# The last three tile places stored from buffers of their own, ahead of the fourth last, and the second product in halves of its hidden values

## The chip, the cores and the metric

The kernel runs on one core of a Trainium2 chip. The metric is the device time of one execution in microseconds (us). Three executions of the kernel before took 1458.82, 1462.7 and 1459.35 us; their median is 1459.35.

## The reference, cut to what matters

An attention layer gives 4608 tokens of 512 numbers each. Two layers of experts follow, and the change lies in them. Each layer picks one of 8 experts for every token and sends the token through that expert's two products (512 to 1024 and 1024 to 512, with a relu between):

```
logits = x @ w_gate (+ a bias in the first layer)
e_idx = np.argmax(logits, axis=1)
for e in range(E):                      # E = 8
    mask = e_idx == e
    h = np.maximum(x[mask] @ w1[e], 0.0)
    out[mask] = gate_w[mask, None] * (h @ w2[e])
```

In the second layer the rows are also multiplied by a sigmoid gate of the chosen expert. The gates are the softmax probability of the chosen expert. Everything is in 32-bit floats.

## The kernel before, in words

**Tiles and places.** The tokens of one expert are gathered into tiles of 128 rows. With 8 experts, a layer needs between 36 and 43 tiles, depending on the data, so the program is written out for 43 places per layer (TILES), 86 in all. A place n has the layer and index `place_of(n)`. The first 36 places of a layer are always used (`sure(n)`); for each of the other seven every engine loads a flag from the table `used` and branches: in the `If` it does the tile's work, in the `Else` it only raises the semaphores that this work would have raised. In this run each layer uses 40 places: 0 to 39 and 43 to 82. The places 83, 84 and 85 are empty.

**The work of a place.** POOL (GpSimd) gathers 128 token rows into one of five buffers `xin` (line 636). PE transposes them (x_transposed, L1657); ACT rounds them to the high part xh (L840) and DVE takes the low part xl (L1030), since each product is made of three matmuls of rounded parts: high x high, high x low, low x high. `first_product` makes 2 halves x 4 chunks x 3 matmuls (L1705, L1706, L1707) into two banks. ACT and DVE apply the relu, each to one half (L844, L1337), PE transposes the hidden values in two halves of four chunks (L1750), ACT writes the high part hh of each half (L855, semaphore s_hh) and DVE the low part hl of each half (L1350, semaphore s_hl). `second_product` makes 8 chunks x 3 matmuls into one bank (L1717 hh with the high weights, L1718 hh with the low weights, L1719 hl with the high weights). DVE scales the rows by their gate into one of three buffers `ys` (scale_y, L1343, semaphore s_y), and POOL stores the rows to their tokens' places with an indirect DMA (store_y, L643). In an empty place all row numbers lie beyond the bound, so the store is issued and moves no row.

**The order on each engine** is written out by hand, as one loop over the places with a lag: at step n PE makes the first product of place n, the transposes of x of place n+1, the second product of place n-1 (`second_of`), and the transposes of the hidden values of place n. So the first product of the next tile covers the time in which hh and hl of a tile are made; at the last used tile, 82, there is no next one. At step n DVE does the relu half of place n (L1337; in the `Else` it raises s_rb, L1402), scale_y of place n-1 (in the `Else` it raises s_y, L1432), and the low part of the hidden values of place n.

**The weights** of two experts lie in `wts`, and a register (`place_in[n]`) says which of the two a tile reads, so the addresses of the matmuls of both products are made at run time. In the trace PE's queue shows, ahead of such a matmul, a register operation (FUSED_REGOPS) and a check of the address (SEQ_ASSERT), under the matmul's own line. L1739 and L1740 are the waits ahead of the second product, L1747 those ahead of the two halves of the transposes of the hidden values. At the start of a step, L1786 to L1792 load the registers of the place.

**The end.** In the second layer POOL's loop stores place n, fetches token numbers and gathers a later place; behind place 80 only stores are left, the last three for places 83, 84 and 85. Each waits for s_y. Then POOL waits until all stores have landed (L697), and all engines meet at the end of the program (L99).

Of the kernel before, what the change touches and what calls it, by code (L numbers as in the profile page):

```python
# [32 lines left out]
XG = 5  # L33
NXO = 3
NY = 3
# [9 lines left out]
GROUPS = -(-TILES // G)  # L45
NI = 8
ALIGN = 64
STRIPE, PHASE = 2048, 704
# [42 lines left out]
def build(nc, q, k, v, w_phi, modality, w_gate1, bias1, w1a, w2a, w_gate2, w_out2, w1b, w2b, const, out):  # L91
# [7 lines left out]
    with ctx:  # L99
# [180 lines left out]
        s_xlast = [sem(f"s_xlast{n}") for n in range(NXO)]  # L280
        s_lgc = sem("s_lgc")

        s_tx, s_xh, s_xl, s_x2 = sem("s_tx"), sem("s_xh"), sem("s_xl"), sem("s_x2")
# [28 lines left out]
        def loaded(i):  # L312

            return 16 * (12 * (i // 3 + 1) - (8 if i % 3 == 0 else 0))

        def stored_before(slots, n):
# [113 lines left out]
        def _(eng):  # L430
# [209 lines left out]
            def store_y(n):  # L640
                L, t = place_of(n)
                eng.wait_ge(s_y, n + 1)
                eng.indirect_dma_start(x_dram if L == 0 else out,  # L643
                                       bass.IndirectOffsetOnAxis(ap=pair2[:, n, 0:1], axis=0),
                                       ys[n % NY][:, :], None, bounds_check=N - 1, oob_is_err=False
                                       ).then_inc(s_out[n % NY], 16)

# [42 lines left out]
            for n in range(TILES, 2 * TILES):  # L690
                store_y(n)
                if n + XG + 3 < 2 * TILES:
                    ids(n + XG + 3)
                if n + XG < 2 * TILES:
                    gather(n + XG)
            for r, value in enumerate(stored_before(NY, 2 * TILES)):
                eng.wait_ge(s_out[r], value)  # L697


# [223 lines left out]
        def _(eng):  # L923
# [415 lines left out]
            def scale_y(n):  # L1339
                eng.wait_ge(s_tile, n + 2)  # L1340
                if n >= NY:
                    eng.wait_ge(s_out[n % NY], 16 * (n // NY))
                eng.tensor_scalar(ys[n % NY][:, :], b_y[:, :], pair2[:, n, 1:2].bitcast(f32), None, ALU.mult  # L1343
                                  ).then_inc(s_y, 1)

# [15 lines left out]
            for n in range(2 * TILES + 3):  # L1361
# [33 lines left out]
                elif now:  # L1395
# [4 lines left out]
                    with eng.Else():  # L1400
                        eng.wait_ge(s_rb, n)
                        eng.sem_inc(s_rb, 1)  # L1402
                        if n == SURE + G:
                            eng.tensor_copy(idx2[:, n:n + G], inval[:, n:n + G]).then_inc(s_idx3, 1)
                            low_x(n + 1)
                            eng.wait_ge(s_xl, n + 2)
                            eng.sem_inc(s_x2, 1)
                        elif not last_of(n):
                            eng.wait_ge(s_xl, n + 1)
                            eng.sem_inc(s_xl, 1)  # L1410
# [64 lines left out]
        def _(eng):  # L1475
# [235 lines left out]

            def second_product(p_):

                for c in range(FC):
                    at = DC * F + c * D
                    wh, wl = (wts[:, bass.ds(p_, 1), s_, at:at + D] for s_ in range(2))
                    eng.matmul(b_y[:, :], hh[:, c, :], wh, start=c == 0, stop=False)  # L1717
                    eng.matmul(b_y[:, :], hh[:, c, :], wl, start=False, stop=False)  # L1718
                    last = eng.matmul(b_y[:, :], hl[:, c, :], wh, start=False, stop=c == FC - 1)  # L1719
                last.then_inc(s_tile, 1)  # L1720
# [12 lines left out]
            def second_of(n):  # L1733
                eng.wait_ge(s_hl, 2 * n + 2)
                if n:
# [3 lines left out]
                eng.wait_ge(s_low[PPS - 1], need_of[n])  # L1739
                eng.sem_inc(s_pe, 1)  # L1740
                second_product(place_in[n])

# [136 lines left out]
```

## Time and profile before

| | before |
|---|---|
| median of three executions | 1459.35 us |
| the profiled execution's own time | 1466.2 us |
| its span, first to last instruction | 1464.3 us |
| PE busy | 1417.5 us, 97% |
| DVE busy | 773.5 us, 53% |
| ACT busy | 588.5 us, 40% |
| POOL busy | 521.1 us, 36% |
| mean granted clock of PE | 0.987 of 2.4 GHz |

The profile is one execution. Its span is what the rows are counted in, from 0 at the first instruction to 1464.3 us at the last; the execution's own time has 1.9 us around that. PE is the matmul engine and PEld its weight load, which runs beside it. A name with a q (PEldq, DVEq, POOLq) is the queue that feeds an engine: waits, branches and register work are done there and are not counted as busy. The queue of PE can be ahead of its matmuls. "Idle before" is the time in which an engine stood still ahead of an instruction, with what released it.

### The profile page before, as it was taken

What the parts mean: (1) busy time and instruction counts of PE and PEld (TensorE: products, weight loads), DVE (VectorE), ACT (ScalarE), POOL (GpSimd) and SP (SyncE); (2) the same over time, 40 slices, a digit from 0 to 9 for tenths busy, and PEclk for the clock granted to TensorE, in tenths of its full rate; (3) what the DMA queues carried; (4) which work ended last, traced back from release to release, by engine and by line L of the source; (5) the groups of instructions that cost most, each with busy time, mean ns of one, the idle gap of its engine ahead of it and who ended that gap; (6) DMA issues with size and microseconds to landing.
All of it is one profiled execution on the core that took longest, in us unless ns stands there. A gap on an engine that the chain in (4) does not pass through costs nothing. (4 is left out here: it accounts for less than half of the span.)

```text
span 1464.3 us, 35053 instructions
## 1 busy us (share of the span) xinstructions
PE 1417.5 (97%) x10894; PEld 1221.9 (83%) x10894; DVE 773.5 (53%) x1412; ACT 588.5 (40%) x1026; POOL 521.1 (36%) x573
## 2 busy tenths in 40 slices
PE   7999999999899999999999999789999999999996
PEld 6999999999778888888888888568888888888884
DVE  4888888898955233253433234556223355335331
ACT  5788878887323121142322123313112233223220
POOL 3445554546542232242333234333222233223221
PEclk9999999999999999999999999899999999999998
DMA  6544444458244111132421112344112343233210
GB/s 135 121 106 111 106 106 107 111 130 220 82 173 147 42 42 41 38 90 92 147 50 37 38 44 100 84 145 152 52 44 86 109 159 131 100 123 127 69 43 28
DMA packets 180854, 141.65 MB, mean 97 GB/s; under 512 B 131131, under 2 KB 149947, under 8 KB 180160
## 3 DMA queue, kind: packets, MB, share of 16 engines
q1 hardware_dynamic: 156976, 92.43, 21.8%
q0 software_dynamic: 19936, 46.42, 10.6%
q8 instruction: 120, 1.97, 0.6%
q10 hardware_dynamic: 3760, 0.33, 0.2%
q14 instruction: 62, 0.51, 0.1%
HBM read 105.92 MB, written 32.67 MB: 95 GB/s over the span
## 5 line engine op out<-in xcount | busy, mean ns | idle before, releaser
L1705 PE MATMUL bank<-wts,xh 128*128 (+1 forms) x640 | 258.6, 404 | 10.3 <-issue 7.2
L855 ACT ACTIVATE hh<-bank 128x512 fp32r<-128x512 f32 x160 | 87.0, 595 | 440.5 <-PE bank L1750 433.1
L1717 PE MATMUL bank<-wts,hh 128*128 (+1 forms) x640 | 259.1, 405 | 2.4 <-DVE hl L1350 2.1
L1706 PE MATMUL bank<-wts,xh 128*128 (+1 forms) x640 | 251.8, 393 | 1.8 <-issue 1.8
L1707 PE MATMUL bank<-wts,xl 128*128 (+1 forms) x640 | 252.6, 395 | 0.8 <-issue 0.8
L1719 PE MATMUL bank<-wts,hl 128*128 (+1 forms) x640 | 251.8, 393 | 0.0
L1718 PE MATMUL bank<-wts,hh 128*128 (+1 forms) x640 | 250.8, 392 | 0.0
L1343 DVE TENSOR_SCALAR ys<-bank,pair 128x512 f32<-128x512 f32 x80 | 60.0, 750 | 283.8 <-PE bank L1719 282.7
L1337 DVE TENSOR_SCALAR hid<-bank 128x512 f32<-128x512 f32 x80 | 55.1, 689 | 202.0 <-PE bank L1707 184.8
L643 POOL DMA_INDIRECT x_tokens<-ys,pair x43 | 43.7, 1016 | 331.9 <-DVE ys L1343 319.4
L643 POOL DMA_INDIRECT out<-ys,pair x43 | 43.6, 1014 | 322.8 <-DVE ys L1343 301.5
L1705 PEld LDWEIGHTS bank<-wts,xh 128*128 128x128 f32 x640 | 121.2, 189 | 35.5 <-issue 12.3
L1706 PEld LDWEIGHTS bank<-wts,xh 128*128 128x128 f32 x640 | 121.3, 190 | 26.8 <-issue 3.2
L1707 PEld LDWEIGHTS bank<-wts,xl 128*128 128x128 f32 x640 | 121.0, 189 | 27.1 <-issue 1.1
L1719 PEld LDWEIGHTS bank<-wts,hl 128*128 128x128 f32 x640 | 121.1, 189 | 26.8
L1717 PEld LDWEIGHTS bank<-wts,hh 128*128 128x128 f32 x640 | 121.3, 190 | 25.8 <-issue 3.1
L1718 PEld LDWEIGHTS bank<-wts,hh 128*128 128x128 f32 x640 | 121.5, 190 | 23.5
L1350 DVE TENSOR_TENSOR hl<-bank,hh 128x512 fp32r<-128x512 f32 x160 | 103.1, 685 | 57.0 <-ACT hh L855 55.4
L934 DVE TENSOR_TENSOR wts<-raw,wts 128x2048 f32 x48 | 107.8, 2288 | 34.9 <-ACT wts L711 26.3
L840 ACT ACTIVATE xh<-bank 128x512 fp32r<-128x512 f32 x82 | 49.0, 598 | 179.4 <-PE bank L1657 162.9
L636 POOL DMA_INDIRECT xin<-x_tokens,pair x83 | 110.1, 1327 | 26.2 <-issue 25.0
L844 ACT ACTIVATE hid<-bank 128x512 f32<-128x512 f32 x80 | 47.5, 594 | 135.3 <-PE bank L1707 108.1
(290 smaller groups left out, 2527.3 us busy)
## 6 DMA issues: line engine op xcount, KB each, us to landing
raw<-in_moe_w SPq DMA_DIRECT2D x52, 1024.0 KB, 9.0
ks<-in_k SPq DMA_DIRECT2D x64, 128.0 KB, 3.0
qs<-in_q SPq DMA_DIRECT2D x64, 128.0 KB, 3.8
vs<-in_v SPq DMA_DIRECT2D x64, 128.0 KB
x_tokens<-xo SPq DMA_DIRECT2D x32, 256.0 KB, 2.7
wts<-raw POOLq DMA_DIRECT2D x4, 1024.0 KB
xin<-x_tokens,pair POOLq DMA_INDIRECT x86
bins<-pair,idx POOLq DMA_INDIRECT x83
```

Source lines behind the costliest of these rows:

```text
L636: eng.indirect_dma_start(xin[n % XG][:, :], None, x_dram, bass.IndirectOffsetOnAxis(ap=pair2[:, n, 0:1], axis=0)).then_inc(s_xin[n % XG], 16)
L643: eng.indirect_dma_start(x_dram if L == 0 else out, bass.IndirectOffsetOnAxis(ap=pair2[:, n, 0:1], axis=0), ys[n % NY][:, :], None, bounds ...
L855: eng.activation(hh[:, half * 4:half * 4 + 4, :].rearrange("p a n -> p (a n)"), src[:, :], ACT.Copy).then_inc(s_hh, 1)
L934: eng.tensor_tensor(wts[:, bass.ds(g % 2, 1), 1, cols], raw[:, i, :].unsqueeze(1), wts[:, bass.ds(g % 2, 1), 0, cols].bitcast(f32), ALU.su ...
L1343: eng.tensor_scalar(ys[n % NY][:, :], b_y[:, :], pair2[:, n, 1:2].bitcast(f32), None, ALU.mult).then_inc(s_y, 1)
L1350: eng.tensor_tensor(hl[:, part, :].rearrange("p a n -> p (a n)"), src[:, :], hh[:, part, :].rearrange("p a n -> p (a n)").bitcast(f32), AL ...
L1705: eng.matmul(dst[:, :], xh[:, c, :], wh, start=c == 0, stop=False)
L1706: eng.matmul(dst[:, :], xh[:, c, :], wl, start=False, stop=False)
L1707: last = eng.matmul(dst[:, :], xl[:, c, :], wh, start=False, stop=c == DC - 1)
L1717: eng.matmul(b_y[:, :], hh[:, c, :], wh, start=c == 0, stop=False)
L1718: eng.matmul(b_y[:, :], hh[:, c, :], wl, start=False, stop=False)
L1719: last = eng.matmul(b_y[:, :], hl[:, c, :], wh, start=False, stop=c == FC - 1)
```

## The change

It has two parts.

1. The stores of the last three places (LAST = 3; places 83, 84, 85). If such a place is used, scale_y writes its result not to `ys` but to the `xin` buffer of that place, whose tokens have been transposed by then, waits for its own write and raises a new semaphore, s_end, by one. If place 83, 84 or 85 is empty, DVE raises s_end by 3, 2 or 1 in the `Else` of the relu half, next to L1402. store_y of these places waits for the place's gather and for s_end instead of s_y. POOL issues them in the order 83, 84, 85 and only then 82; before it was 82, 83, 84, 85. They raise s_yend, which POOL waits for at the end together with the three semaphores of `ys`.
2. second_product runs over two halves of the hidden values. In each half come the eight matmuls with hh (four chunks, high and low weights), then the four with hl. A wait for the part that is read stands ahead of each of these four groups: hh first half, hl first half, hh second half, hl second half. Before, one wait for both halves of hl stood ahead of the whole product, and a chunk's three matmuls stood together. This holds for all places.

```diff
+LAST = 3
+        s_end, s_yend = sem("s_end"), sem("s_yend")
+        def last_ones(n):
+            return n - (2 * TILES - LAST)
             def store_y(n):
                 L, t = place_of(n)
-                eng.wait_ge(s_y, n + 1)
+                src, done = ys[n % NY], s_out[n % NY]
+                if last_ones(n) >= 0:
+                    eng.wait_ge(s_xin[n % XG], 16 * (n // XG + 1))
+                    eng.wait_ge(s_end, last_ones(n) + 1)
+                    src, done = xin[n % XG], s_yend
+                else:
+                    eng.wait_ge(s_y, n + 1)
                 eng.indirect_dma_start(x_dram if L == 0 else out,
                                        bass.IndirectOffsetOnAxis(ap=pair2[:, n, 0:1], axis=0),
-                                       ys[n % NY][:, :], None, bounds_check=N - 1, oob_is_err=False
-                                       ).then_inc(s_out[n % NY], 16)
+                                       src[:, :], None, bounds_check=N - 1, oob_is_err=False
+                                       ).then_inc(done, 16)
...
             for n in range(TILES, 2 * TILES):
-                store_y(n)
+                if last_ones(n) < -1:
+                    store_y(n)
...
-            for r, value in enumerate(stored_before(NY, 2 * TILES)):
+            for n in range(2 * TILES - LAST, 2 * TILES):
+                store_y(n)
+            store_y(2 * TILES - LAST - 1)
+            for r, value in enumerate(stored_before(NY, 2 * TILES - LAST)):
                 eng.wait_ge(s_out[r], value)
+            eng.wait_ge(s_yend, 16 * LAST)
...
             def scale_y(n):
                 eng.wait_ge(s_tile, n + 2)
-                if n >= NY:
+                dst = ys[n % NY]
+                if last_ones(n) >= 0:
+                    dst = xin[n % XG]
+                    eng.wait_ge(s_tx, n + 1)
+                elif n >= NY:
                     eng.wait_ge(s_out[n % NY], 16 * (n // NY))
-                eng.tensor_scalar(ys[n % NY][:, :], b_y[:, :], pair2[:, n, 1:2].bitcast(f32), None, ALU.mult
-                                  ).then_inc(s_y, 1)
+                scaled = eng.tensor_scalar(dst[:, :], b_y[:, :], pair2[:, n, 1:2].bitcast(f32), None, ALU.mult)
+                scaled.then_inc(s_y, 1)
+                if last_ones(n) >= 0:
+                    eng.wait_ge(s_y, n + 1)
+                    eng.sem_inc(s_end, 1)
...
                         eng.sem_inc(s_rb, 1)
+                        if last_ones(n) >= 0:
+                            eng.sem_inc(s_end, 2 * TILES - n)
...
-            def second_product(p_):
-
-                for c in range(FC):
-                    at = DC * F + c * D
-                    wh, wl = (wts[:, bass.ds(p_, 1), s_, at:at + D] for s_ in range(2))
-                    eng.matmul(b_y[:, :], hh[:, c, :], wh, start=c == 0, stop=False)
-                    eng.matmul(b_y[:, :], hh[:, c, :], wl, start=False, stop=False)
-                    last = eng.matmul(b_y[:, :], hl[:, c, :], wh, start=False, stop=c == FC - 1)
+            def second_product(p_, n):
+
+                for half in range(2):
+                    for m, (h_, ready) in enumerate(((hh, s_hh), (hl, s_hl))):
+                        eng.wait_ge(ready, 2 * n + half + 1)
+                        if half == 0 and m == 0:
+                            eng.sem_inc(s_pe, 1)
+                        for c in range(half * FC // 2, (half + 1) * FC // 2):
+                            at = DC * F + c * D
+                            for s_ in range(2 - m):
+                                last = eng.matmul(b_y[:, :], h_[:, c, :], wts[:, bass.ds(p_, 1), s_, at:at + D],
+                                                  start=c + m + s_ == 0, stop=c + m == FC)
                 last.then_inc(s_tile, 1)
...
             def second_of(n):
-                eng.wait_ge(s_hl, 2 * n + 2)
                 if n:
                     eng.wait_ge(s_y, n)
                 else:
                     eng.wait_ge(s_read1, B)
                 eng.wait_ge(s_low[PPS - 1], need_of[n])
-                eng.sem_inc(s_pe, 1)
-                second_product(place_in[n])
+                second_product(place_in[n], n)
```

## Rows read from the trace of the kernel before

**Rows 1.** The page: PE's busy time, and L1717 among the costliest groups.
```profile
PE 1417.5 (97%) x10894; PEld 1221.9 (83%) x10894; DVE 773.5 (53%) x1412; ACT 588.5 (40%) x1026; POOL 521.1 (36%) x573
...
L1717 PE MATMUL bank<-wts,hh 128*128 (+1 forms) x640 | 259.1, 405 | 2.4 <-DVE hl L1350 2.1
```

**Rows 2.** The timeline, POOL and DVE at the end: start, us, what.
```profile
1443.17 1.02 POOL L643 DMA_INDIRECT out<-ys,pair  x1 [9.99 <-DVE ys L1343]
...
1451.89 0.75 DVE L1343 TENSOR_SCALAR ys<-bank,pair 128x512 f32<-128x512 f32 x1 [7.94 <-PE bank L1719]
...
1453.47 1.00 POOL L643 DMA_INDIRECT out<-ys,pair  x1 [9.28 <-DVE ys L1343]
...
1457.73 0.98 POOL L643 DMA_INDIRECT out<-ys,pair  x1 [1.36 <-DVEq L1432]
1459.02 0.98 POOL L643 DMA_INDIRECT out<-ys,pair  x1 [0.30 <-issue]
```

**Rows 3.** L697 and L99, queues: duration ns min/median/max, first and last start us.
```profile
L697 POOLq EVENT_SEMAPHORE  x1: 2804/2804/2804, 1458.3 to 1458.3; - x1
...
L99 DVEq DRAIN  x1: 17/17/17, 1457.8 to 1457.8; - x1
...
L99 POOLq DRAIN  x1: 2766/2766/2766, 1461.3 to 1461.3; - x1
```

**Rows 4.** L1402 on VectorE's queue, from 1441 us on.
```profile
L1402 DVEq EVENT_SEMAPHORE  x3: 21/21/21, 1444.8 to 1456.6; - x3
```

**Rows 5.** Stretches near the landing: us, busy of engines, PEclk, DMA share, GB/s.
```profile
1454.80:1456.20 1.40, 0.00 (x0) 0.00 (x0) 0.00 (x0) 0.00 (x0) 0.82 (x1) 0.53 0.32 116
1456.20:1456.70 0.50, 0.00 (x0) 0.00 (x0) 0.00 (x0) 0.00 (x0) 0.17 (x1) 0.50 0.00 0
1456.70:1457.10 0.40, 0.00 (x0) 0.00 (x0) 0.00 (x0) 0.00 (x0) 0.00 (x0) 0.50 0.09 1
```

**Rows 6.** L855 by its line; then the timeline of the last two second products.
```profile
L855 ACT ACTIVATE hh<-bank x2: 592/594/597, 1442.0 to 1442.5; 128x512 fp32r<-128x512 f32 x2
...
1435.81 0.48 PE L1717 MATMUL bank<-wts,hh 128*128 x1
...
1436.12 0.40 PE L1718 MATMUL bank<-wts,hh 128*128 x1
...
1441.16 0.39 PE L1719 MATMUL bank<-wts,hl 128*128 x1
...
1442.03 1.08 ACT L855 ACTIVATE hh<-bank 128x512 fp32r<-128x512 f32 x2 [5.33 <-PE bank L1750]
1442.65 1.29 DVE L1350 TENSOR_TENSOR hl<-bank,hh 128x512 fp32r<-128x512 f32 x2 [0.32 <-ACT hh L855]
...
1444.54 0.70 PE L1717 MATMUL bank<-wts,hh 128*128 x1 [2.12 <-DVE hl L1350]
...
1451.46 0.39 PE L1719 MATMUL bank<-wts,hl 128*128 x1
```

**Rows 7.** The stretch behind the stall: us, busy of engines, PEclk, DMA share, GB/s.
```profile
1444.70:1448.00 3.30, 3.30 (x8) 2.63 (x9) 0.00 (x0) 0.00 (x0) 0.00 (x0) 0.50 0.21 79
```

**Rows 8.** The timeline of PE at two other gaps, and the stretch behind one.
```profile
944.61 0.79 PE L1705 MATMUL bank<-wts,xh 128*128 x1 [5.44 <-issue]
...
955.36 0.49 PE L1705 MATMUL bank<-wts,xh 128*128 x1 [0.99 <-issue]
...
955.00:959.00 4.00, 3.64 (x16) 2.95 (x16) 3.53 (x17) 0.59 (x2) 2.95 (x3) 1.00 0.03 3
```

**Rows 9.** L1747, PE's queue, in an ordinary tile and near the layer's end.
```profile
L1747 PEldq EVENT_SEMAPHORE  x2: 51/51/51, 1191.4 to 1192.4; - x2
...
L1747 PEldq EVENT_SEMAPHORE  x2: 51/51/51, 924.6 to 924.7; - x2
```

**Rows 10.** L1717, L1718 and L1719 in one second product, 1433 to 1442 us.
```profile
L1717 PEldq SEQ_ASSERT  x8: 18/18/18, 1434.4 to 1438.0; - x8
...
L1718 PEldq FUSED_REGOPS  x8: 46/46/46, 1434.7 to 1438.3; - x8
...
L1719 PEldq SEQ_ASSERT  x8: 18/18/18, 1434.8 to 1438.4; - x8
L1719 PEld LDWEIGHTS bank<-wts,hl x8: 187/188/188, 1436.1 to 1440.9; 128*128 128x128 f32 x8
```

## The prediction

> **What bounds the kernel now.** I read the page first: PE is busy for 97% of the span, and in the list of costliest groups with the idle time ahead of each, the second product (L1717) stood idle for 2.4 us in 80 tiles, 2.1 of them for the low part of the hidden values, L1350 [rows 1]. It is one stall, at the last tile; elsewhere the first product of the next tile lies between a tile's hidden values and its second product. So time is to be had only where PE stands still, where it runs slowly, and behind its last matmul. The timeline of the end shows the last: 1453.47 is the store of place 82, the last place used, right behind its scaling; two of the three stores that follow for places 83 to 85, which hold no token, are shown with it, 1457.73 behind a wait for VectorE's queue at L1432, and 1459.02 [rows 2]. The wait of L697 for the landings ends at 1458.3 + 2.8 = 1461.1, POOL drains for 2.8 us and the program ends at 1464.3 [rows 3]. From the last matmul's end (1451.46 + 0.39 = 1451.85) [rows 6] to the end are 12.5 us without PE.
>
> **The stores.** Three empty stores go ahead of the store of place 82, and each counts in full. They wait for s_end now. VectorE skips place 83 and raises s_end by three behind L1402, which first ran at 1444.8 [rows 4]; POOL is free since 1444.2, when its store of place 81 ended. From release to the start of a store go 0.83 us (scaling ends 1452.64, store 1453.47), and two stores in a row stand 1.29 apart [rows 2], so they take POOL from 1445.7 to 1449.3. Behind them only place 82's store is queued, and its result is there at 1449.8 (below). They cost nothing, with 0.5 us to spare; without that cover each tenth that they are late is a tenth at the end. Late next is the landing of place 82's own store, issued at 1453.47: its packets fall between 1454.8 and 1456.2, with a last stir up to 1457.1 [rows 5] that can be its last packets or the first of place 83's. So the last landing comes 1461.1 - 1457.1 = 4.0 to 1461.1 - 1456.2 = 4.9 us earlier against the last product. I take **-4.0**, the reading in which that last stir is place 82's own. VectorE's queue has to be done too: it drained at 1457.8 [rows 3], moves with the last product (2.9 earlier, below), and is then ahead of POOL's drain. One more semaphore is waited for at the end: **+0.1**, by the waits below.
> The Trainium skill (DMA: Bandwidth & Descriptors, Anatomy of one DMA) gives such a transfer 2.0 us plus its bytes at 436 GB/s, an estimate of 2.6 us for these 262 kB, against up to 3.6 in the rows; by it the landing would be near 1456.1 and this term -5.0.
>
> **The last second product.** It starts at 1444.54 now, when hl is whole (1442.65 + 1.29 = 1443.94), so 0.60 us from release to matmul [rows 6]. After the change it needs the first half of hh, there at 1442.03 + 0.59 = 1442.62, and with the same 0.60 starts at 1443.22: **-1.3**. Its other waits are over in time: hl's first half at about 1443.3 against a use eight matmuls (1.8 us) after the start, the second halves at 1443.1 and 1443.9 against uses past 1445.9.
> Then the clock. The last product took 1444.54 to 1451.85, 7.31 us; the one before 1435.81 to 1441.16 + 0.39 = 1441.55, 5.74 us [rows 6]. The granted clock is 0.50, the 1.2 GHz level, from 1444.7 to 1448.0 [rows 7], and PE had stood still for 2.12 us before it. The gap that remains, 1442.42 to 1443.22, is 0.8 us. A gap of 0.99 us is followed by the full 2.4 GHz [rows 8], and 0.8 lies nearer to that than to 2.12. So **-1.6** (bounds -1.6 and 0), and place 82 is scaled by 1452.64 - 2.9 = 1449.8.
>
> **What the halves cost in all tiles.** The matmuls stay 24, some 0.23 us apart, and are only reordered; except at the last tile the hidden values have long been ready. Added are three waits per product in PE's queue. Two waits with little between them stand 0.1 apart (L1747 at 924.6 and 924.7) [rows 9]; I take 0.11 each, 0.33 per product, or 0 where a wait rides on the next instruction. The queue is ahead of the array: the check of the first L1717 ran at 1434.4, its matmul at 1435.8, the last L1719's at 1438.4, its weights at 1440.9 [rows 6, 10]. In an ordinary tile it then stands still because it is too far ahead: the two waits of L1747 are 1.0 apart there (1191.4, 1192.4) [rows 9], and there are two such stretches per tile, so some 1.2 us or more of slack cover 0.33. The cover is gone only where register loads and branches for places that may be unused fill the queue: at the change of layer, where it runs straight from the products of places 38 and 39 to the idle of 5.44 us released by issue [rows 8], 2 x 0.33; and in the last four tiles, where of 4 x 0.33 the lead of 1.4 hides all but some 0.1. Together **+0.7**; bounds 0, and 2.2 for all of some seven products near both ends.
> A second cost no row shows. In a group of three matmuls the first two have a register operation and a check, the third (L1719) only a check: from L1717's check to L1719's are 0.4 us for two, the group takes (1438.4 - 1434.8) / 7 = 0.51, so L1719 takes 0.1 where the others take 0.2 [rows 10]. It shares its address with the first. In the new order other matmuls lie between, and if the address is made anew, each product takes 8 x 0.1 = 0.8 us more. I take 0, since the address kept today survives the matmul between and nothing overwrites the place's register; the other end is a rival.
>
> **Sum:** -4.0 + 0.1 - 1.3 - 1.6 + 0.7 = -6.1 us. The span goes from 1464.3 to 1458.2, the profiled execution from 1466.2 to 1460.1. It lies 6.9 above the median of the three runs; the sum is a tail of fixed length, so the median goes from 1459.35 to **1453.2**. About 0.3%, 4.4 us, is what a measurement of this kernel can tell from no change.
>
> **Rivals.**
> *The clock falls all the same.* For: no row has a gap of just this size behind the same work. The Trainium skill (TensorE: Matmul & The Clock Gate, A second HAM failure mode) says that short idles between groups of matmuls can bring the clock down again and again, which speaks against splitting a product; the full clock behind 0.99 us doesn't bear it out here. Price 1.6: 1454.8.
> *PE's queue becomes the bound near both layer ends,* if addresses are made anew: 0.8 + 0.33 = 1.1 us per product. The slack of ordinary tiles just covers it; the last three products of the first layer lose some 2.8, the last four tiles 4.5 less about 1.5 of lead, 3.0. -6.8 + 5.8 = -1.0: 1458.3. Against: today's shared address.
> *Each wait opens a gap in the array* (the slower side). Place: the three boundaries inside each of 80 products, 240 in all. A product's first two matmuls start 0.31 apart (1435.81, 1436.12), later ones 0.23 [rows 6]; if every wait did so, 240 x 0.085 = 20.4, and -6.8 + 20.4 gives 1473. It decides from 6.8 / 240 = 0.028 us per wait. Against: the queue is over a microsecond ahead, and the first matmul's lag can come from the transposes before it.
> *The stores don't get ahead,* since s_end or a gather of places 83 to 85 comes late: then -1.3 - 1.6 + 0.7 = -2.2 is left, 1457.1. Against: L1402 at 1444.8.
>
> **How the numbers follow.** Forecast 0.68, clock 0.10, queue 0.12, gaps 0.06, stores 0.04. The forecast's own terms reach from -7.8 (1451.5) to -4.6 (1454.7). The range, 1451.0 to 1458.4, adds half a microsecond of the runs' spread below and takes in the clock, stores and queue cases above. Faster by over 0.3% (under 1455.0): 0.68 and half of the clock case, 0.73. Within: its other half, queue and stores, 0.21. Slower: 0.06.
>
> **What would show it.** Right: three stores between 1445 and 1450 and one behind the last scaling; L1717's idle down to 0.8 us, with matmuls of 0.39 after it; the landing wait over 3.2 us before the end; ordinary tiles as far apart as before. Wrong: half clock behind the last transposes; register operations on the low-part line; tiles further apart in mid-layer; the gap at the change of layer grown by microseconds.

## The result, and the profile after

The changed kernel takes **1454.22 us** (median of 10 runs, 1453.12 to 1456.18); the kernel before, measured beside it, takes 1460.64 (10 runs, 1457.94 to 1462.7). The ratio is 0.9958, with a 95% interval of 0.9949 to 0.9967: 6.1 us less by the ratio, 6.4 by the medians. 1453.2 was predicted, 6.1 less than the 1459.35 of the three runs known then.

The profiled execution of after took 1453.15 us (span 1451.3), one of the shortest of its ten; that of before took 1466.2, longer than all its ten timed runs. The pair of profiles differs by 13.0 us, twice what the runs do. So the two are compared by sections, from one scaling to the next, and not by their ends. The page of after first:

```profile
PE 1413.2 (97%) x10894; PEld 1221.0 (84%) x10894; DVE 773.6 (53%) x1412; ACT 588.8 (41%) x1026; POOL 525.0 (36%) x573
...
L1748 PE MATMUL bank<-wts,hh 128*128 (+1 forms) x1280 | 327.3, 398 | 1.1 <-ACT hh L872 0.9
...
L1748 PE MATMUL bank<-wts,hl 128*128 (+1 forms) x640 | 172.6, 392 | 0.0
```

The matmuls are as many as before, and the one stall of the second product is down from 2.4 us behind VectorE's hl [rows 1] to 1.1, of which 0.9 behind ScalarE's hh. The timeline of the last two places (L1364 scales, L872 and L1374 make hh and hl, L655 stores, L1748 is the second product):

```profile
1436.38 0.75 DVE L1364 TENSOR_SCALAR ys<-bank,pair 128x512 f32<-128x512 f32 x1 [4.17 <-PE bank L1748]
1436.81 1.08 ACT L872 ACTIVATE hh<-bank 128x512 fp32r<-128x512 f32 x2 [5.33 <-PE bank L1778]
1437.44 1.29 DVE L1374 TENSOR_TENSOR hl<-bank,hh 128x512 fp32r<-128x512 f32 x2 [0.32 <-ACT hh L872]
1437.96 1.02 POOL L655 DMA_INDIRECT out<-ys,pair  x1 [9.99 <-DVE ys L1364]
...
1438.12 2.13 PE L1748 MATMUL bank<-wts,hh 128*128 x8 [0.90 <-ACT hh L872]
...
1440.59 1.00 POOL L655 DMA_INDIRECT out<-xin,pair  x1 [1.62 <-DVEq L1428]
...
1443.19 0.99 POOL L655 DMA_INDIRECT out<-xin,pair  x1 [0.30 <-issue]
1443.91 0.75 DVE L1364 TENSOR_SCALAR ys<-bank,pair 128x512 f32<-128x512 f32 x1 [5.18 <-PE bank L1748]
1445.45 0.98 POOL L655 DMA_INDIRECT out<-ys,pair  x1 [1.27 <-DMA out<-xin,pair]
```

Against [rows 2, 6] one sees three things. The product starts at 1438.12 while VectorE still works on hl (until 1437.44 + 1.29 = 1438.73): 0.6 us before the end of hl, where before it started 0.6 behind it. The three stores out of xin (1440.59, 1441.89, 1443.19) lie under the product. And the store of place 82 (1445.45) comes right behind its scaling, as the last. The view puts its wait down to a landing, but it waits for s_y alone: it stands 0.79 us behind the scaling's end (1444.66), as in e1 below (0.80), where that landing had been over a microsecond earlier. Then the granted clock (PEclk) behind the stall, and the wait, drains and s_end on the queues:

```profile
1437.90:1444.00 6.10, 5.75 (x24) 4.50 (x24) 0.92 (x3) 0.00 (x0) 3.81 (x4) 1.00 0.13 43
```

```profile
L714 POOLq EVENT_SEMAPHORE  x1: 2781/2781/2781, 1445.3 to 1445.3; - x1
...
L100 POOLq DRAIN  x1: 2766/2766/2766, 1448.3 to 1448.3; - x1
L100 PEldq DRAIN  x1: 8/8/8, 1449.5 to 1449.5; - x1
L100 DVEq DRAIN  x1: 17/17/17, 1449.9 to 1449.9; - x1
...
L1428 DVEq EVENT_SEMAPHORE  x3: 21/21/21, 1439.7 to 1448.7; - x3
```

The clock is 1.00, full speed, where it was 0.50 in the profile of before [rows 7]. The last landing is there at 1445.3 + 2.8 = 1448.1, so 2.6 us behind the issue; POOL drains for the same 2.77 us as before [rows 3], and that ends the program at 1451.3, with VectorE's and TensorE's queues done 1.4 and 1.8 us earlier. Places 83 to 85 are empty in this run, so what the new path costs when one of them holds tokens is not measured.

Two lengths serve the experiments too. **The last product** is the distance between the last two scalings, 1451.89 - 1441.59 = 10.30 us before and 1443.91 - 1436.38 = 7.53 after. Before's last scaling but one:

```profile
1441.59 0.75 DVE L1343 TENSOR_SCALAR ys<-bank,pair 128x512 f32<-128x512 f32 x1 [4.17 <-PE bank L1719]
```

**The tail** is the time from the start of the last scaling to the end, 1464.34 - 1451.89 = 12.45 before and 1451.30 - 1443.91 = 7.39 after (spans to the hundredth). That is -2.8 and -5.1, together -7.8. The 35 tiles in the middle of layer 2 take 430.23 us before and 430.27 after. The other 5.2 of the 13.0 lie elsewhere. 0.6 lie ahead of the first scaling (403.31 and 402.69), where before ran at half clock for 3.4 us from 383.1 on and after didn't. 1.5 lie between the first two scalings, at full clock in both; before's TensorE stood still there for 1.05 us behind ScalarE's yt (L1768). And 3.1 lie at the change of layer (91.6 and 88.5), which the change does touch; the experiments below find nothing of it there.

### The profile page after: what moved, and what is told of

It is laid out like the page before. It is cut to its first block and busy times, and to the rows that moved or that the text cites. A ratio compares the mean times of both kernels' runs of the same rounds, so it can differ in the third digit from the quotient of the medians.

```text
span 1451.3 us, 35060 instructions
## 1 busy us (share of the span) xinstructions
PE 1413.2 (97%) x10894; PEld 1221.0 (84%) x10894; DVE 773.6 (53%) x1412; ACT 588.8 (41%) x1026; POOL 525.0 (36%) x573
## 5 line engine op out<-in xcount | busy, mean ns | idle before, releaser
L1748 PE MATMUL bank<-wts,hh 128*128 (+1 forms) x1280 | 327.3, 398 | 1.1 <-ACT hh L872 0.9
L1748 PEld LDWEIGHTS bank<-wts,hh 128*128 128x128 f32 x1280 | 235.7, 189 | 47.7 <-issue 1.6
L872 ACT ACTIVATE hh<-bank 128x512 fp32r<-128x512 f32 x160 | 87.0, 595 | 445.4 <-PE bank L1778 445.4
L1364 DVE TENSOR_SCALAR ys<-bank,pair 128x512 f32<-128x512 f32 x80 | 60.0, 750 | 284.6 <-PE bank L1748 284.6
L1748 PE MATMUL bank<-wts,hl 128*128 (+1 forms) x640 | 172.6, 392 | 0.0
L655 POOL DMA_INDIRECT x_tokens<-ys,pair x43 | 43.8, 1019 | 326.1 <-DVE ys L1364 312.2
L655 POOL DMA_INDIRECT out<-ys,pair x40 | 40.7, 1016 | 312.0 <-DVE ys L1364 292.0
L1748 PEld LDWEIGHTS bank<-wts,hl 128*128 128x128 f32 x640 | 120.7, 189 | 26.6
L1374 DVE TENSOR_TENSOR hl<-bank,hh 128x512 fp32r<-128x512 f32 x160 | 103.0, 686 | 55.2 <-ACT hh L872 55.2
L642 POOL DMA_INDIRECT xin<-x_tokens,pair x83 | 113.6, 1369 | 26.1 <-issue 25.0
L631 POOL DMA_INDIRECT pair<-bins,rowi x80 | 78.4, 980 | 35.5 <-issue 24.2
L728 ACT ACTIVATE wts<-raw 128x2048 f32 x48 | 89.3, 1913 | 4.0 <-issue 3.5
```

Of the source, the lines that this page charges most:

```text
L631: eng.indirect_dma_start(pair2[:, n, :], None, bins[L], bass.IndirectOffsetOnAxis(ap=rowi[L][:, t:t + 1], axis=0)).then_inc(s_id[k % NI], 16)
L642: eng.indirect_dma_start(xin[n % XG][:, :], None, x_dram, bass.IndirectOffsetOnAxis(ap=pair2[:, n, 0:1], axis=0)).then_inc(s_xin[n % XG], 16)
L655: eng.indirect_dma_start(x_dram if L == 0 else out, bass.IndirectOffsetOnAxis(ap=pair2[:, n, 0:1], axis=0), src[:, :], None, bounds_check= ...
L728: eng.activation(wts[:, bass.ds(g % 2, 1), 0, i * PIECE:(i + 1) * PIECE], raw[:, i, :].unsqueeze(1), ACT.Copy).then_inc(s_round, 1)
L872: eng.activation(hh[:, half * 4:half * 4 + 4, :].rearrange("p a n -> p (a n)"), src[:, :], ACT.Copy).then_inc(s_hh, 1)
L1364: scaled = eng.tensor_scalar(dst[:, :], b_y[:, :], pair2[:, n, 1:2].bitcast(f32), None, ALU.mult)
```

## The experiments

All experiments but the changed kernel itself stand on a common base: five register loads (turn, need, until and sets) are written so that the program states the bounds of the value. This puts one more check behind each of these loads in the queues (the expectations speak of four such loads; it is five). The first two runs measure what that does by itself, with before's and after's code; all others are compared with these two. The edit:

```diff
-                    eng.load(need_reg[n % 2], need[L][0:1, t:t + 1])
-                    need_of[n] = eng.snap(need_reg[n % 2])
+                    need_of[n] = eng.value_load(need[L][0:1, t:t + 1], min_val=0, max_val=2 * E)
```

**c_before** (before with bounded loads), expected:

> The kernel before, with four register loads bounded (one more check in the queue behind 83 loads on PE and 80 each on ACT and DVE), as base for the others. Both theories: within 1 us of the kernel before, ratio 0.9993 to 1.0007, if the checks ride in idle queues; if PE's queue is the bound near both layer ends, up to 8 x 0.1 = 0.8 us more.

**c_after** (after with bounded loads), expected:

> The changed kernel with the same four bounded loads. Against c_before: -6.1 us (ratio 0.9958), as the change without the bounds. The profile of after shows terms of -5.0 (stores) and -2.8 (halves) in one execution, -7.8 in sum. Theory A (those terms hold in every execution, and something gives back 1 to 2 us elsewhere) expects its tail again: 7.4 us from the start of the last scaling to the end, and a last second product 7.5 us behind the one before, with the idle spread elsewhere larger than in c_before. Theory B (the half clock in the last product comes only in some executions of the kernel before) expects the same tail in c_after and nothing lost elsewhere.

**e1_stores_only** (c_after with before's second product and its wait for all of hl), expected:

> Only the stores moved; second product as before. Prediction's term: -4.0 + 0.1 = -3.9 us against c_before (ratio 0.9973). By the profile of after, where place 82's store landed 2.6 us behind its issue: -5.0 (0.9966). If the empty stores didn't matter: 0. From the start of the last scaling to the end: 8.5 us by the first, 7.4 by the second, 12.4 by the third.

```diff
             def second_of(n):
+                eng.wait_ge(s_hl, 2 * n + 2)
...
-                second_product(place_in[n], n)
+                eng.sem_inc(s_pe, 1)
+                second_product(place_in[n])
```

**e2_halves_only** (c_before with after's second_product and second_of, the stores as before), expected:

> Only the second product in halves; stores as before. Prediction's terms: -1.3 - 1.6 + 0.7 = -2.2 us against c_before (0.9985). By the profile of after (checks carry the waits, no cost): -2.8 (0.9981). Theory B (half clock only in some executions): between -1.2 and -2.8, by how often c_before has it. Waits that open gaps in the array: slower by up to 20 us.

**e3_halves_last** (c_after with the product by halves from place 82 on, of which 82 alone is used, and whole at all others), expected:

> c_after, but the second product goes by halves only at places 82 to 85; at all others it is whole, behind one wait for both halves of hl, as before. The prediction's +0.7 us for the waits in PE's queue: 0.7 us faster than c_after (up to 2.2). The profile of after (the three waits ride on address checks, a product's 24 checks span 4.0 to 4.2 us in both kernels, the address is not made anew): same time as c_after, within 0.1%, and the same time between tiles, 12.29 us in mid second layer and 13.57 in the first.

```diff
             def second_of(n):
+                halves = n >= 2 * TILES - LAST - 1
+                if not halves:
+                    eng.wait_ge(s_hl, 2 * n + 2)
...
-                second_product(place_in[n], n)
+                if halves:
+                    second_product(place_in[n], n)
+                else:
+                    eng.sem_inc(s_pe, 1)
+                    whole_product(place_in[n])
```

**e4_waits_own** (c_after with an instruction of its own in TensorE's queue at each of the three added waits), expected:

> c_after with a queue instruction of its own (an increment of an unused semaphore) at each of the three inner waits, 0.15 us each, 0.45 us per product. The prediction's picture of the queue (slack over 1 us in ordinary tiles, none at the change of layer and little in the last four tiles): +0.9 us at the change of layer and +0.5 at the end, 1 to 2 us in all, nothing in ordinary tiles. If the array were tied to the queue everywhere: +36 us.

```diff
                         eng.wait_ge(ready, 2 * n + half + 1)
-                        if half == 0 and m == 0:
-                            eng.sem_inc(s_pe, 1)
+                        eng.sem_inc(s_pe, 1)
```

**e5_waits_twelve** (the same with four at each, twelve per product), expected:

> c_after with four such queue instructions at each inner wait, 12 in all, 1.8 us per product. The slack read from the rows of an ordinary tile is 1.2 us between L1747's waits and the load, and some 0.4 within the product, 1.6 to 2 us in all. So ordinary tiles are at the edge: between 0 and 0.6 us each (0 to 40 us in sum) and near both layer ends 1.8 us for each of about eight products, less 1.5: +13. Expected +13 to +50. A queue with no effect: 0.

**e7_start_hl2** (c_after, but the product of place 82 starts when all of hl is there), expected:

> c_after, but the product of place 82 starts only when both halves of hl are there, as before the change; the order of its matmuls stays the new one. From last scaling but one to last scaling: 8.7 us at full clock, 10.3 if half clock follows the stall of 2.1 us, against 7.6 in c_after. Theory A (a stall of 2.1 us always brings half clock): 10.3, +2.7 us against c_after. Theory B (it does so only in some executions; the profile of c_before had none): +1.1 in most, the mean +1.1 to +2.

```diff
             def second_of(n):
+                if n == 2 * TILES - LAST - 1:
+                    eng.wait_ge(s_hl, 2 * n + 2)
```

**e6_start_hl1** (the same with 2 * n + 1: the first half of hl), **c_before_b** (c_before once more) and **e8_hold** (below), expected:

> The after kernel with the bounded loads, except that the second product of place 82 starts only when the first half of hl is there (all of hh and half of hl), where after starts it on the first half of hh. The stall ahead of it is then about 1.6 us, between the 0.8 of after and the 2.1 of before. Theory (the earlier start is worth its own length, and no less stall does anything more unless the clock falls): the last two scalings stand 8.0 to 8.4 us apart (7.6 in after, 8.7 in e7), and the time lies 0.4 to 0.8 us above the after kernel. Rival (a stall of 1.6 us already lets the clock fall): 9.6 us or more between the last two scalings, and 1.6 us on the time.

> The before kernel with the bounded loads once more, one look, to see how often the clock falls behind the stall of 2.1 us ahead of the last product. Theory (the level depends on where the stall falls in the clock's own schedule, so it comes in some executions only; 1 of 4 profiles so far): full clock is the likelier, and the last two scalings stand 8.7 us apart. Rival (the first profile's fall was the rule for this kernel): 1.2 GHz behind the stall and 10.3 us.

> The after kernel with the bounded loads, and two waits added: behind the scaling of place 82 on VectorE, and behind its second product on TensorE, each queue now waits until store 82 has landed before it goes into the branches of the empty places. Asked: why the last of store 82's sixteen parts lands at 2.60 us in the profile of after, where no instruction fetch lies across it, and at 3.3 to 4.1 us wherever a fetch of 0.9 to 1.3 us begins 1.3 to 1.7 us behind its issue. Theory (the fetch is that of VectorE or TensorE, going into the skip branches, and it holds one queue up): the fetch moves behind the landing, and store 82 lands 2.6 us behind its issue. Rival (the fetch is GpSimd's own, or the late part has another cause): the fetch stays at 1.3 us and the landing at 3.4. By both the span does not gain: VectorE's last branches took about 5.5 us behind the last scaling and now begin some 2.5 us later, so the tail from the last scaling grows from 8.1 to between 8.5 and 11 us, and the time is 1 to 3 us above the after kernel with bounded loads (1456.2).

In e8 this stands in VectorE's loop, and the same wait behind second_of(n - 1) in TensorE's:

```diff
                     with eng.If(use[n - 1] != 0):
                         scale_y(n - 1)
+                        if n == 2 * TILES - LAST:
+                            eng.wait_ge(s_out[(n - 1) % NY], 16 * ((n - 1) // NY + 1))
```

Measured (ratio to the runs of before beside it, with its 95% interval; the two lengths and the stall ahead of the last product from the profile of each):

| kernel | median us | ratio | last product | tail | stall | clock behind it |
|---|---|---|---|---|---|---|
| before | 1460.64 | 1 | 10.30 | 12.45 | 2.12 | half |
| after | 1454.22 | 0.9958 [0.9949, 0.9967] | 7.53 | 7.39 | 0.90 | full |
| c_before | 1461.38 | 1.0010 [1.0000, 1.0021] | 8.71 | 12.98 | 2.12 | full |
| c_before_b | 1461.71, one run | | 8.71 | 12.99 | 2.12 | full |
| c_after | 1456.16 | 0.9962 [0.9949, 0.9976] | 7.60 | 8.18 | 1.0 | full |
| e1_stores_only | 1458.31 | 0.9976 [0.9966, 0.9986] | 8.78 | 8.25 | 2.11 | full |
| e2_halves_only | 1461.61 | 0.9996 [0.9980, 1.0011] | 7.60 | 12.99 | 0.99 | full |
| e3_halves_last | 1456.24 | 0.9980 [0.9966, 0.9995] | 7.52 | 8.23 | 0.9 | full |
| e4_waits_own | 1458.56 | 0.9990 [0.9981, 0.9999] | 7.80 | 8.87 | 1.2 | full |
| e5_waits_twelve | 1476.78 | 1.0119 [1.0102, 1.0136] | 9.98 | 8.94 | 2.48 | full |
| e7_start_hl2 | 1458.22 | 0.9985 [0.9976, 0.9995] | 8.72 | 8.40 | 2.11 | full |
| e6_start_hl1 | 1456.66 | 0.9967 [0.9944, 0.9990] | 8.12 | 8.19 | 1.52 | full |
| e8_hold | 1460.41 | 0.9998 [0.9989, 1.0007] | 7.60 | 12.00 | 1.0 | full |

The experiments' medians come from three groups of runs (c_before, c_after, e1, e2; e3, e4, e5, e7; e8, e6, c_before_b), and before itself had 1461.4, 1460.0 and 1461.2 in them; medians are compared within a group only, and across groups the ratios are. The two lengths repeat far better than the times do: c_before and c_before_b agree in both to 0.01 us. Most kernels' runs spread by 2 to 5 us, and the profiles show where: the first scaling comes between 402.4 and 405.7 us, though no edit touches what lies before it, and the change of layer takes 88.5 (after) to 91.6 (before), and on the common base 89.3 to 90.4 (e5 aside), with whole products and with halves alike.

**The base.** The bounded loads cost 0.1% in before's code by the ratio, with an interval that touches 1.0000, and nothing by the medians. The step from c_before to c_after is 0.9962 - 1.0010 = -0.5% by the ratios and 5.2 us by the medians; the real change is -0.42%, 6.1 us. So the base carries the change whole. It isn't neutral in the tail, though: c_before's is 12.98 where before's is 12.45, since VectorE's queue lets the store of place 84 go 4.8 us behind that of place 82, and 4.3 in before. Of c_after's two expectations, B came true for the last product (nothing given back elsewhere, full clock in c_before), but the tail of 7.4 did not come again: it is 8.18.

**Stores against halves.** With the stores alone the tail falls from 12.98 to 8.25 and the last product stays (8.71, 8.78); with the halves alone the last product falls from 8.71 to 7.60 and the tail stays (12.98, 12.99). Both at once give 7.60 and 8.18. The parts simply add: -4.7 and -1.1, against -5.9 for both. In the timed runs the stores are plain (e1 against c_before: -0.34%, 5 us, by the ratios, and 3.1 us by the medians). The halves alone are not: e2 stands 0.14% below c_before by the ratios and 0.2 us above it by the medians. It is a gain of 1.1 us that the profile resolves and the timed runs don't.
The end of e2 on POOL's timeline shows what the halves can't reach:

```profile
1448.73 1.00 POOL L641 DMA_INDIRECT out<-ys,pair  x1 [6.58 <-DVE ys L1339]
1450.54 0.99 POOL L641 DMA_INDIRECT out<-ys,pair  x1 [0.81 <-DVEq L1428]
1453.54 0.98 POOL L641 DMA_INDIRECT out<-ys,pair  x1 [2.00 <-DVEq L1428]
1454.83 0.98 POOL L641 DMA_INDIRECT out<-ys,pair  x1 [0.30 <-issue]
```

Place 82's store is issued at 1448.73 and the last empty one 6.1 us later, because VectorE needs until then to get through its branches for places 83 and 84 (L1428). Nothing of it depends on how fast the product was.

**The waits in TensorE's queue.** e3 has the three waits at one used place instead of at 80 products, and the timed runs show no gain: its ratio, 0.9980, is no lower than c_after's 0.9962, and the intervals overlap. The sections are sharper. Its 35 tiles in mid-layer take 430.27 us, c_after's 430.27, c_before's 430.24; the next two tiles 24.57 in all three. The change of layer takes 89.3 to 90.4 in the five profiles on this base that have halves there (mean 89.9) and 89.7 to 89.9 in the four that don't (mean 89.8). So the waits cost nothing to 0.1 us where +0.7 was expected. The queue shows why. In the product of place 81 in after:

```profile
L1748 PEldq SEQ_ASSERT  x24: 18/18/18, 1429.1 to 1433.2; - x24
L1748 PEldq FUSED_REGOPS  x17: 46/46/151, 1428.9 to 1432.7; - x17
L1748 PEld LDWEIGHTS bank<-wts,hh x16: 187/188/192, 1430.6 to 1434.8; 128*128 128x128 f32 x16
```

There are 24 checks and 17 register operations for 24 matmuls, as many as before (9 with L1717, 8 with L1718, none with L1719), and no event instruction on this line. So the waits have no instruction of their own; that they ride as conditions on those that were there is the reading that is left. The check of the first matmul is 1.5 us ahead of its weights. e4 and e5 give the waits instructions of their own, and then the queue bites. Two scalings in mid-layer 2, after and then e5:

```profile
1153.63 0.75 DVE L1364 TENSOR_SCALAR ys<-bank,pair 128x512 f32<-128x512 f32 x1 [4.17 <-PE bank L1748]
1165.93 0.75 DVE L1364 TENSOR_SCALAR ys<-bank,pair 128x512 f32<-128x512 f32 x1 [4.17 <-PE bank L1748]
```

```profile
1162.42 0.75 DVE L1360 TENSOR_SCALAR ys<-bank,pair 128x512 f32<-128x512 f32 x1 [4.17 <-PE bank L1744]
1174.94 0.75 DVE L1360 TENSOR_SCALAR ys<-bank,pair 128x512 f32<-128x512 f32 x1 [4.17 <-PE bank L1744]
...
1441.13 0.75 DVE L1360 TENSOR_SCALAR ys<-bank,pair 128x512 f32<-128x512 f32 x1 [4.21 <-PE bank L1744]
1455.45 0.75 DVE L1360 TENSOR_SCALAR ys<-bank,pair 128x512 f32<-128x512 f32 x1 [4.28 <-PE bank L1744]
```

12.30 us per tile have become 12.52 with twelve instructions, and 14.32 near the end, where branches and loads for places that may be unused fill the queue too. By sections e5 loses against c_after 9.1 us in 35 tiles, 3.4 at the change of layer, 4.0 in the next two tiles, 2.4 in the last product and 0.8 in the tail, and nothing in layer 1 (its 35 ordinary tiles 477.36 against 477.50). In all it is 20.5 us above e3, its neighbour in the same group, inside the 13 to 50 expected. e4, with three instructions, loses nothing in mid-layer (430.27), 1.0 in the next two tiles and 0.2 in the last product. The 0.9 expected for it at the change of layer isn't to be seen (90.1, within the 89.3 to 90.4 of the others). The cover named in the prediction is there in mid-layer for three instructions and gone for twelve, and near the end three are already too many. They would have cost some 1.2 us there, if they had been instructions. (e4's timed runs lie 2.3 us above e3's; of the rest 0.6 is its tail, where a landing came late, as shown below.)

**The start and the clock.** e7 gives back the early start alone: the last product is 8.72, like c_before's 8.71. e6 starts on the first half of hl and lies between, at 8.12. The line of the stall in c_before, e6 and e7 (idle and releaser in brackets):

```profile
1440.74 0.50 PE L1713 MATMUL bank<-wts,hh 128*128 x1 [2.12 <-DVE hl L1346]
```

```profile
1440.64 2.11 PE L1744 MATMUL bank<-wts,hh 128*128 x8 [1.52 <-DVE hl L1370]
```

```profile
1440.87 1.42 PE L1744 MATMUL bank<-wts,hh 128*128 x5 [2.11 <-ACTq L932]
```

The timed runs agree in order: e7 lies 2.0 us above e3, where 1.1 to 2 was expected against c_after, and e6's ratio is 0.0005 above c_after's, 0.7 us. The stalls are 2.12, 1.52 and 2.11 us, against 1.0 in c_after, and the last product is 8.71, 8.12, 8.72 against 7.60: it is longer by what the stall is longer, and by nothing more. In before the same stall of 2.12 us was followed by half clock and cost another 1.6 us. The window behind c_before's stall shows the difference to [rows 7]:

```profile
1440.60:1444.00 3.40, 3.26 (x14) 2.77 (x15) 0.00 (x0) 0.00 (x0) 0.00 (x0) 1.00 0.21 80
```

A clock of 1.00, behind the same idle of 2.12 us. Of five profiles with a stall of 2.1 us (before, c_before, c_before_b, e1, e7) one shows half clock, and e5 with 2.48 us doesn't. So the fall is real where it comes, but it doesn't follow from the stall alone. The four at full speed all have bounded loads, and before's own code has one profile; that the loads keep the fall away is a rival that these rows leave. A second place speaks for chance from execution to execution. At 383 us, far ahead of anything that an edit touches, all profiles have an idle of 2.6 to 2.75 us behind VectorE's xl (2.25 in c_before), and the clock falls in or right behind it in six of thirteen: before, e1, e2, e3, e4 and e8, with bounded loads and without. e1 and then after:

```profile
382.67 0.47 PE L1727 MATMUL bank<-wts,xh 128*128 128x512 f32 x1 [2.74 <-DVE xl L1044]
384.10:387.30 3.20, 3.20 (x9) 2.45 (x9) 2.96 (x10) 0.51 (x2) 0.91 (x1) 0.50 0.37 97
```

```profile
383.07 0.47 PE L1731 MATMUL bank<-wts,xh 128*128 128x512 f32 x1 [2.74 <-DVE xl L1047]
384.10:387.30 3.20, 3.20 (x16) 2.65 (x15) 2.96 (x11) 0.84 (x2) 1.25 (x2) 1.00 0.37 97
```

How often the fall comes behind the last stall in before's own code one profile can't say, and what decides it stays open.

**Where the tail's last microsecond is.** Store 82 landed 2.6 us behind its issue in after, and 3.4 in c_after. The views of the DMA over the stretch from the issue to the landing, c_after and then e8 (packets of each queue, MB and share of the DMA engines; last line: us from issue to landing):

```profile
q0 software_dynamic: 80, 0.15, 11.1%
q8 instruction: 1, 0.02, 1.6%
q14 instruction: 1, 0.01, 0.6%
issues: line engine op xcount, KB each, median us to landing
out<-ys,pair POOLq DMA_INDIRECT x1, 3.4
```

```profile
q0 software_dynamic: 80, 0.15, 12.4%
issues: line engine op xcount, KB each, median us to landing
out<-ys,pair POOLq DMA_INDIRECT x1, 2.6
```

In c_after an instruction fetch (q8) of 0.9 us begins 1.3 us behind the issue. In e8, where VectorE and TensorE hold still until the landing, there is none, and the store lands after 2.6 us. The other profiles say the same. A store lands in sixteen parts; fifteen are there after 2.6 to 2.7 us in every profile. The last is late in all ten in which a fetch of 0.9 to 1.4 us lies across it: 3.3 to 3.6, and 4.0 and 4.1 where the fetch took 1.4 and 1.3 us (c_before_b, e4). It is there at 2.60 in the three without such a fetch (after, e5, e8; in after and e5 the next one begins 3.1 and 2.8 us behind the issue). So it is VectorE or TensorE going into the branches of the empty places that fetches code, and with the fetch over the landing one part of the last result is late. That the part stands behind the fetch on one DMA engine is the likely reading, but the rows don't tell the sixteen engines apart. The theory held, its rival (GpSimd's own fetch) fell.

The expected time of e8 was missed: the tail grew by 3.8 us against c_after's where 0.4 to 2.9 was expected. Its drains:

```profile
L100 POOLq DRAIN  x1: 2766/2766/2766, 1453.4 to 1453.4; - x1
L100 DVEq DRAIN  x1: 17/17/17, 1459.5 to 1459.5; - x1
L100 PEldq DRAIN  x1: 8/8/8, 1460.8 to 1460.8; - x1
```

Let go at 1453.2 (1450.57 + 2.6), VectorE's queue takes 6.3 us through the empty places and TensorE's 7.6; I had counted VectorE's alone. In after the same walk takes 5.2 us from the scaling's end (1444.66 to 1449.9) and 5.6 from the last matmul's (1443.87 to 1449.5), about as long as landing and drain together (5.4); it hides there only because it begins with the product's end.

## Why the prediction came out right

Its mechanism and its total held; its terms did not all. By its steps:

- **Stores, -4.0: too small, by how much is open.** Measured -5.1 between the profiles of before and after, -4.7 on the common base. That the empty stores fit under the product was right (1440.59 to 1444.2, done 0.5 us before the scaling's end, and 0.8 us from there to the store). The step that is off is "I take -4.0, the reading in which that last stir is place 82's own". The reading was right: the landing did take 3.6 us in before. What was wrong is to carry it over as fixed. Before's end was set by the last empty store (1459.02, 5.55 us behind store 82), and after's by store 82, which landed in 2.6 us, not in 3.6, since no fetch lay across it. But that is one profile of after. The five kernels that end in the same way, with neither held queues nor added increments (c_after, e1, e3, e6, e7), all landed late, with tails of 8.18 to 8.40; against before's 12.45 that would be -4.1 to -4.3. They have bounded loads, and whether after's own executions land like them or like its profile no second profile tells.
  The Trainium skill's estimate (DMA: Bandwidth & Descriptors, Anatomy of one DMA) was worked out for 262 kB, which is a full tile. Place 82 isn't full: its store moves 0.15 MB, where that of place 81 moves 0.26. The DMA view's line of the queue behind each of the two issues in after, place 82 and then 81:

```profile
q0 software_dynamic: 80, 0.15, 12.8%
q0 software_dynamic: 80, 0.26, 23.0%
```

  By the Trainium skill's sum 0.15 MB would take 2.3 us, an estimate, and the undisturbed landing took 2.60; a full tile would take 2.6, and place 81's took 2.78 in before. So its figure is 0.2 to 0.3 us short here, and that the prediction's 2.6 met the landing of place 82 is chance.
- **Earlier start, -1.3: right, a little large.** The start moved by 1.2 us against the end of hl (from 0.6 behind it to 0.6 ahead of it), 1.1 on the base. From the first half of hh (1436.81 + 0.59 = 1437.40) to the first matmul are 0.72 us, not 0.60.
- **Clock, -1.6: wrong as a fixed term.** The row was read rightly, but one profile can't tell that a fall comes every time. Four other profiles with this stall, all on the common base, ran on at full speed, so in the runs the term is worth -1.6 times a share; one in five would make it -0.3, an estimate. That after's 0.90 us keeps the full clock was right in this profile, and no profile with a stall up to 1.6 us fell. The Trainium skill's warning (TensorE: Matmul & The Clock Gate, A second HAM failure mode) did not show: in all profiles with halves the clock behind the last stall is full.
- **Waits in the queue, +0.7: 0 to 0.1.** The lower bound held: the waits add no instruction. The rival of addresses made anew fell with it (17 register operations, as before), and so did the gaps in the array (mid-layer tiles equal to 0.001 us each, where the rival's price decided from 0.028 us per wait). The reasoning on cover was sound for mid-layer and the last tiles, as e4 and e5 show, and gave a loss at the change of layer that e4 doesn't have; but nothing needed covering.
- **Extra wait at the end, +0.1: 0.** From the last landing to POOL's drain are 0.2 us, before and after.
- **The stores don't get ahead:** fell, s_end was raised from 1439.7 on.

The terms as measured are -5.1 - 1.2 - 0.3 = -6.6 with a fifth of the clock term, or -4.3 - 1.2 - 0.3 = -5.8 with c_after's late landing, and the -6.1 to -6.4 of the runs lie between. The predicted -6.1 came from a store term 0.1 to 1.1 too small and a queue term 0.7 too large on the one side, and a clock term about 1.3 too large on the other. The total was right partly by luck, by errors that cancel. That the profiled execution lay 6.9 above the median was the clue: it held some 5 us at places that the change has no part in, or that other executions don't have, and the clock term was read out of it.

## What to carry to other kernels

Work that needs no result (here the store of a place without tokens) belongs ahead of the last result; what it takes at the end is the full chain of branches, issue and landing of the last of it. Judge a wait added to a queue by whether it becomes an instruction: count the instructions of the line in the queue, and price only those, against the lead that the queue has in that stretch. And before a stretch at half clock, or a landing time, is booked as fixed, look at a second profile of the same kernel.

## What the hardware showed beyond that

- With an instruction fetch of 0.9 to 1.4 us across a store's landing, one of its sixteen parts came 0.7 to 1.5 us late (ten profiles); with the engines held still (e8) it landed at 2.60 us, as in after and e5.
- An indirect store of 128 rows landed 2.08 us behind its issue when it moved nothing (before, place 85), 2.60 with 0.15 MB (after, place 82) and 2.78 with 0.26 MB (before, place 81).
- The same idle of 2.12 us of TensorE ahead of the same matmuls was followed by the 1.2 GHz level in one of five profiles, and by 2.4 GHz in four; 2.48 us in e5 were followed by 2.4 GHz too. The idle at 383 us (2.6 to 2.75, 2.25 in c_before) came with a fall to 1.2 GHz in six of thirteen.
- Skipping three empty places takes 6.3 us of VectorE's queue and 7.6 of TensorE's (e8), more than landing (2.6) and POOL's drain (2.77) together. A version in which the engines leave the loop at the first empty place was not tried; by these rows it would spare the fetches across the landing, at most the 0.8 us between a landing at 3.4 and one at 2.6.
